# Operands laid out by the host instead of transposed on TensorE, in a three-stage fp32 kernel

**Profiler page.** One profiled execution on the slowest core, in us unless ns is written; L12 is line 12 of the kernel. 1 busy time (PEld: TensorE's weight loads), 2 busy tenths in 40 slices (PEclk: granted clock), 3 DMA queues, 4 the chain that ended last, 5 costly groups with the idle time before them and its releaser, 6 DMA issues.

```text
span 881.3 us, 15264 instructions
## 1 busy us (share of the span) xinstructions
PE 864.9 (98%) x5610; PEld 803.2 (91%) x5610; DVE 502.8 (57%) x1195; ACT 417.2 (47%) x767; POOL 33.0 (4%) x34
## 2 busy tenths in 40 slices
PE   6989999999999999999999999999999999999998
PEld 5869989999899999989999989898998989899996
DVE  3496674665747567474664828447380837438280
ACT  4463444344343444434344837446472737446371
POOL 4130000000000000000005000000000000000000
PEclk9999999999999999999999999999999999999999
DMA  9825614343143442242112011020302011020101
GB/s 265 222 35 131 144 50 110 107 107 93 30 104 94 107 94 55 79 94 95 54 54 79 31 59 44 36 78 1 102 1 77 37 47 54 36 77 0 48 0 60
DMA packets 106701, 65.90 MB, mean 75 GB/s; under 512 B 81490, under 2 KB 89706, under 8 KB 106668
## 3 DMA queue, kind: packets, MB, share of 16 engines
q1 hardware_dynamic: 106628, 65.45, 27.9%
q10 hardware_dynamic: 40, 0.01, 0.0%
HBM read 46.58 MB, written 18.87 MB: 74 GB/s over the span
## 4 chain that ended last, share of the span: by engine, by line
PE 94%; DVE 2%; DMA 2%; SPq 1%; ACT 0%; issue 0%; ACTq 0%
PE ps L366 47%; PE ps L562 22%; PE ps L386 11%; PE ps L323 4%; PE ps L345 4%; PE ps L359 2%; PE ps L480 2%; PE ps L335 2%; DMA kv_raw<-v_dram 1%; DMA work<-moe_w_out_dram 1%; DVE sq_xn L917 0%; SPq L175 0%; PE ps L466 0%; DVE ssq L898 0%; DVE ms L900 0%; DVE x_gated_split L927 0%
## 5 line engine op out<-in xcount | busy, mean ns | idle before, releaser
L366 PEld LDWEIGHTS ps<-x_gated_split,w_product_split 128*128 128x128 f32 x1536 | 204.3, 188 | 0.5
L366 PE MATMUL ps<-x_gated_split,w_product_split 128*128 128x288 f32 x1536 | 204.8, 294 | 0.0
L562 PE MATMUL ps<-w_in_split,v_hg_split 128*128 128x512 f32 x832 | 194.6, 389 | 0.0
L562 PEld LDWEIGHTS ps<-w_in_split,v_hg_split 128*128 128x128 f32 x832 | 155.7, 188 | 32.0
L1079 DVE SCALAR_TENSOR_TENSOR work<-work,const_cols 128x576 f32<-128x576 f32 x64 | 52.4, 819 | 151.2 <-ACT work L830 151.2
L366 PE MATMUL ps<-w_sp_split,v_hg_split 128*128 128x288 f32 x896 | 125.8, 297 | 0.0
L366 PEld LDWEIGHTS ps<-w_sp_split,v_hg_split 128*128 128x128 f32 x896 | 119.8, 188 | 0.0
L366 PE MATMUL ps<-x_gated_split,w_in_split 128*128 128x288 f32 x768 | 105.6, 296 | 0.0
L366 PEld LDWEIGHTS ps<-x_gated_split,w_in_split 128*128 128x128 f32 x768 | 102.4, 188 | 0.1
L386 PE MATMUL ps<-w_in_split,x_gated_split 128*128 128x512 f32 x384 | 92.9, 398 | 0.0
L386 PEld LDWEIGHTS ps<-w_in_split,x_gated_split 128*128 128x128 f32 x384 | 72.1, 191 | 14.8
(11 more groups left out here) (103 smaller groups left out, 907.2 us busy)
## 6 DMA issues: line engine op xcount, KB each, us to landing
gated_scratch<-work SPq DMA_DIRECT2D x32, 288.0 KB, 2.1
q_raw<-gated_scratch SPq DMA_DIRECT2D x8, 1152.0 KB, 5.5
kv_raw<-k_dram SPq DMA_DIRECT2D x32, 256.0 KB, 4.5
kv_raw<-v_dram SPq DMA_DIRECT2D x8, 1024.0 KB, 7.1
q_raw<-q_dram SPq DMA_DIRECT2D x32, 256.0 KB, 4.5
out_dram<-sq_xn SPq DMA_DIRECT2D x32, 256.0 KB, 2.0
work<-moe_w_in_dram SPq DMA_DIRECT2D x3, 1024.0 KB, 8.2
kv_raw<-moe_w_out_dram SPq DMA_DIRECT2D x1, 2048.0 KB, 8.4
```

Of the source, the lines that this page charges most:

```text
L366: last = pe.matmul(pair[bank][:, c, :], st, mo[:, c * HALF:(c + 1) * HALF], start=(n == 0), stop=(n == len(steps) - 1))
L562: last = pe.matmul(PS[:, ROW_BANK[i], :], x, wout2[:, w, f, :], start=(f == 0 and n == 0), stop=(f == FT - 1 and n == len(PASSES) - 1))
```

**Old kernel.**

- time, median of 3 runs: 882.77 us (882.76 to 883.62)
- span of the profiled execution: 881.3 us, 15264 instructions
- TensorE (PE) busy: 864.9 us (98%)
- VectorE (DVE), ScalarE (ACT), GpSimd (POOL) busy: 502.8, 417.2, 33.0 us
- chain of work that ended last: PE 94%, DVE 2%, DMA 2%
- PE busy from 0 to 6.40 us, and from 27.70 to 56.50 us: 0.00 us, and 24.30 of 28.80 us
- PE busy from 56.50 to 84.60 us, and granted clock: 27.97 of 28.10 us, 0.94
- PE busy from 84.60 to 180.80 us, and granted clock: 96.20 of 96.20 us, 1.00

**Computes.**

```python
kv  = np.einsum('bhsd,bhse->bhde', k, v)
out = np.einsum('bhsd,bhde->bhse', q, kv)                 # linear attention, per head 64 x 64
x   = out / sqrt(mean(out * out, -1) + 1e-06) * g_norm    # then heads are joined: x is (8, 576, 512)

h = np.maximum(x @ w_in, 0.0)                             # 512 -> 1024
u, v = h[..., :512], h[..., 512:]
v_n = (v - mean(v)) / sqrt(var(v) + 1e-06)
v_s = np.einsum('ts,bsd->btd', w_spatial, v_n) + b_spatial[None, :, None]
y = (u * v_s) @ w_out                                     # 512 -> 512

h = np.maximum(y @ w_in2, 0.0)                            # 512 -> 1024
c = conv over the sequence, 3 taps, one weight per channel (conv_w)
result = (h * sigmoid(c)) @ w_out2                        # 1024 -> 512
```

**Modification.** The host hands over q with the head dimension on partitions (`q_T`), w_out and w_spatial transposed, the convolution weights and g_norm as columns, and k and v with one long row for each partition. The tile `q_T` in SBUF, the transposes of q, w_out, w_spatial and the constants, and the copies that ScalarE made of them go. Low parts of w_spatial are now computed by GpSimd from SBUF. The first half of the product W runs over chunks j of the contraction, into four PSUM banks, each chunk as soon as its 128 rows of both operands are in and split.

```diff
 def load_kv(a):
-    km = kv_main[0].rearrange("p (j h d) -> p j h d", j=FULL, h=H)
-    for j in range(FULL):
-        src = k[a, :, 0:FULL * P, :].rearrange("h (p j) d -> p j h d", j=FULL)[:, j, :, :]
-        sp.dma_start(km[:, j, :, :], src).then_inc(s_kv_in, DMA)
-    sp.dma_start(kv_main[1].rearrange("p (h n) -> p h n", h=H),
-                 v[a, :, 0:FULL * P, :].rearrange("h (p j) d -> p h (j d)", j=FULL)).then_inc(s_kv_in, DMA)
...
+    sp.dma_start(KV[:, :, 0:FULL, :], kv_main_dram[a]).then_inc(s_kv_in, DMA)
+    sp.dma_start(KV[0:REST, :, FULL, :], kv_rest_dram[a]).then_inc(s_kv_in, DMA)
 def load_q(a):
-    for i in range(NT):
...
+    sp.dma_start(QR[:, :, :], q_T[a].rearrange("m p t -> p m t")).then_inc(s_q_in, DMA)
...
-sp.dma_start(wo_raw, w_out.rearrange("(j p) n -> p j n", p=P)).then_inc(s_wo_in, DMA)
-for c in (0, 1):
-    sp.dma_start(w2_raw[c], w[:, :, c * F1:(c + 1) * F1]).then_inc(s_w2_in[c], DMA)
+for j in range(MT):
+    sp.dma_start(wo_raw[:, j, :], w_out_T[j * P:(j + 1) * P, :]).then_inc(s_wo_in[j], DMA)
+    sp.dma_start(w2_raw[0][:, j, :], w2[:, j, 0:F1]).then_inc(s_w20_in[j], DMA)
+sp.dma_start(w2_raw[1], w2[:, :, F1:F2]).then_inc(s_w21_in, DMA)

 # tensor
-def q_transpose(a, i):
...
 def o_product(a, i):
-    pe.wait_ge(s_qT, a * NT + i + 1)
+    n = P if i < FULL else REST
     if i == 0:
+        pe.wait_ge(s_q_in, (a + 1) * DMA)
         pe.wait_ge(s_kvbd, a + 1)
     else:
         pe.wait_ge(s_sq, a * NT + i)
     for m in range(MT):
-        last = pe.matmul(PS[:, OB, m * P:(m + 1) * P], QT[:, i % 2, m * P:(m + 1) * P], kvbd[:, m, :],
+        last = pe.matmul(PS[0:n, OB, m * P:(m + 1) * P], QR[:, m, i * P:i * P + n], kvbd[:, m, :],
                          start=True, stop=True)
 def attend(a):
-    q_transpose(a, 1)
     o_product(a, 0)
     yield
-    q_transpose(a, 2)
     o_product(a, 1)
     x_transpose(a, 0)
     yield
...
 def body(b, ahead):
...
         v_product(b, i)
-        if first and i < 2:
-            sp_transpose(3 + i)
+        if first and i == 0:
+            o_product(0, 4)
+            x_transpose(0, 3)
...
-    if ahead:
-        q_transpose(b + 1, 0)
...
-pe.wait_ge(s_ident, 1)
-pe.wait_ge(s_wo_in, DMA)
 for j in range(MT):
+    pe.wait_ge(s_woT, j + 1)
+    pe.wait_ge(s_w2_lo0, j + 1)
     for i in range(MT):
-        last = pe.transpose(PS[:, j, i * P:(i + 1) * P], wo_raw[:, i, j * P:(j + 1) * P], ident[:, :])
-    last.then_inc(s_woT_p, 1)
+        for t, (x, w) in enumerate(PASSES):
+            last = pe.matmul(PS[:, i, :], woT[:, x, j, i * P:(i + 1) * P], w2[0][:, w, j, :],
+                             start=(j == 0 and t == 0), stop=(j == MT - 1 and t == 2))
+        if j == MT - 1:
+            last.then_inc(s_W, 1)
...
 w_product(0)
 w_product(1)
+kv_product(0)
 w_product(2)
+pe.wait_ge(s_ident, 1)
+o_product(0, 0)
 w_product(3)
-w_product(4)
-kv_product(0)
-for i in range(NT):
...                          # the transposes of q, with o_product(0, 0) and (0, 1)
-w_product(5)
-x_transpose(0, 0)
+o_product(0, 1)
+x_transpose(0, 0)
 o_product(0, 2)
-w_product(6)
 x_transpose(0, 1)
 o_product(0, 3)
-w_product(7)
-sp_transpose(0)
 x_transpose(0, 2)
-o_product(0, 4)
-sp_transpose(1)
-sp_transpose(2)
-x_transpose(0, 3)
 pe.wait_ge(s_win, MT)
 body(0, True)
```

More of the change, by code:

```diff
@@ L53, with build @@
 PASSES = [(HI, HI), (HI, LO), (LO, HI)]
-def build(nc, q, k, v, g_norm, w_in, w_sp, b_sp, w_out, w_in2, conv_w, w_out2, gated_dram, out):
+def build(nc, q_T, kv_main_dram, kv_rest_dram, consts, w_in, w_sp_T, b_sp, w_out_T, w_in2, w_out2, gated_dram, out):
     with ExitStack() as ctx:
@@ L88, in build @@
         hg_rest = [HG[:, :, FULL * P:FULL * P + P], XR[:, :].rearrange("p (f t) -> p f t", f=FT)]
[L91 to L95, removed]
+        KV = sb("kv_raw", [P, 2, NT, M])
+        QR = sb("q_raw", [P, MT, S])
+        gt_raw = QR[:, :, :]
         WK = sb("work", [P, 4480])
@@ L204, in _ @@
             sp.dma_start(wv_raw, w[:, :, F1:F2]).then_inc(s_win_in, DMA)
-            sp.wait_ge(s_kv, 1)
-            for i in range(NT):
[L207 to L210, removed]
+            sp.wait_ge(s_woT, MT)
+            sp.dma_start(wu_raw, w[:, :, 0:F1]).then_inc(s_winu_in, DMA)
+            sp.dma_start(sp_raw[:, 0:FULL, :], w_sp_T[0:FULL * P, :].rearrange("(j p) t -> p j t", p=P)).then_inc(s_sp_in, DMA)
+            for c in (0, 1):
+                sp.dma_start(sp_raw[c * REST:(c + 1) * REST, FULL, :], w_sp_T[FULL * P:S, :]).then_inc(s_sp_in, DMA)
             for r in (64, 96):
                 sp.dma_start(b_raw[r:r + 1, :], b_sp.rearrange("(a n) -> a n", a=1)).then_inc(s_b_in, DMA)
-            sp.wait_ge(s_woT_p, MT)
-            sp.dma_start(wu_raw, w[:, :, 0:F1]).then_inc(s_winu_in, DMA)
-            sp.wait_ge(s_qtp, NT)
+            sp.wait_ge(s_kv, 1)
+            load_kv(1)
+            sp.wait_ge(s_o, NT)
             load_q(1)
-            sp.wait_ge(s_sp_T, NT)
-            sp.wait_ge(s_b, 1)
-            load_kv(1)
             with sp.Fori(0, B - 2) as b:
@@ L299, in _ @@
                                    ALU.subtract).then_inc(s_winu, 1)
+            for j in range(NT):
+                pool.wait_ge(s_sp_hi, j + 1)
+                if j < FULL:
+                    pool.tensor_tensor(wsp[:, LO, j, :], sp_raw[:, j, :], wsp[:, HI, j, :].bitcast(F32),
+                                       ALU.subtract).then_inc(s_sp_lo, 1)
+                else:
+                    pool.tensor_tensor(wspB[0:REST, :], sp_raw[0:REST, j, :], wspA[0:REST, :].bitcast(F32),
+                                       ALU.subtract).then_inc(s_sp_lo, 1)
             for f in range(FT):
@@ L313, in kv_product, with o_product @@
                 pe.wait_ge(s_sq, a * NT)
-                km = kv_main[0].rearrange("p (j n) -> p j n", j=FULL)
-                vm = kv_main[1].rearrange("p (h j d) -> p j h d", h=H, j=FULL)
                 for hp in range(MT):
-                    h0 = hp * CH
+                    n = slice(hp * P, (hp + 1) * P)
                     for j in range(NT):
[L319 to L323, removed]
+                        last = pe.matmul(PS[:, OB, n], KV[:, 0, j, n], KV[:, 1, j, n], start=(j == 0), stop=(j == NT - 1))
                 last.then_inc(s_kv, 1)
-            def q_transpose(a, i):
+            def o_product(a, i):
+                n = P if i < FULL else REST
                 if i == 0:
[L328 to L338, removed]
-                pe.wait_ge(s_qT, a * NT + i + 1)
-                if i == 0:
+                    pe.wait_ge(s_q_in, (a + 1) * DMA)
                     pe.wait_ge(s_kvbd, a + 1)
@@ L350, in x_transpose @@
                 pe.wait_ge(s_norm, a * NT + i + 1)
[L351 to L357, removed]
+                pe.wait_ge(s_x, a * NT + i)
                 for m in range(MT):
@@ L481, in w_product @@
                                          start=(j == 0 and t == 0), stop=(j == MT - 1 and t == 2))
                 last.then_inc(s_W, 1)
-            def sp_transpose(j):
-                if j == 0:
-                    pe.wait_ge(s_sp_in, 2 * NT * DMA)
-                    pe.wait_ge(s_qT, NT)
-                if j == 2:
-                    pe.wait_ge(s_W_lo, 2 * MT)
-                if j >= 3:
-                    pe.wait_ge(s_sp_lo, j - 1)
-                for i in range(NT):
-                    n = P if i < FULL else REST
-                    src = KV[0:n, _sp_at(i) + j * P:_sp_at(i) + (j + 1) * P]
-                    dst = PS[:, _sp_bank(j) + i // FULL, (i % FULL) * P:(i % FULL) * P + n]
-                    last = pe.transpose(dst, src, ident[0:n, 0:n])
-                last.then_inc(s_sp_T, 1)
@@ L500, in _ @@
             w_product(0)
             w_product(1)
-            pe.wait_ge(s_const_in, (1 + CH) * DMA)
-            NR = K * FT + 1
-            pe.transpose(PS[:, TB, 0:NR], rows[:, :], ident[0:NR, 0:NR]).then_inc(s_const_T, 1)
+            kv_product(0)
             w_product(2)
+            pe.wait_ge(s_ident, 1)
+            o_product(0, 0)
             w_product(3)
-            w_product(4)
-            kv_product(0)
-            for i in range(NT):
-                if i == 0:
-                    pe.wait_ge(s_const, 1)
-                    pe.wait_ge(s_q_in, NT * DMA)
-                if i == 1:
-                    pe.wait_ge(s_woT, MT)
-                for m in range(MT):
-                    last = pe.transpose(PS[:, _q_bank(i), m * P:(m + 1) * P], QR[:, i, m * P:(m + 1) * P], ident[:, :])
-                last.then_inc(s_qtp, 1)
-                if i in (1, 3):
-                    o_product(0, i // 2)
@@ L692, in body @@
                     v_relu(b, i)
-                    if isinstance(b, int) and b == 0 and i < 2:
-                        sp_hi(3 + i)
+                    if isinstance(b, int) and b == 0 and i == 0:
+                        square(0, 4)
+                        x_hi(0, 3)
+                        root(0, 4)
                     if i:
@@ L699, in body @@
                     v_root(b, i)
```

(119 more changed lines are left out.)

149 lines of the change are left out of this document (49 added, 100 removed).

**Outcome.** Change in run time: -1.6%.

| | before | after |
|---|---|---|
| time, median of 4 runs | 882.76 us (882.54 to 883.62) | 868.96 us (866.86 to 869.62) |
| ratio | | 0.9842, 95% interval 0.983 to 0.9854 |
| span of the profiled execution | 881.3 us | 867.7 us |
| TensorE busy | 864.9 us | 844.2 us |
| first product of q with k-v, batch 0, starts at | 33.30 us | 32.97 us |

The account below looks back on a forecast made before the run. The prediction took TensorE to bound the kernel (busy 96.20 of 96.20 us after 84.60 us). The loop's 15.4 us plus the prologue's 10.3 made about 26, so 882.8 becomes 857 us, range 851 to 863.

Parts of the forecast that it names:

- 10.3 us had been forecast: Prologue: 5.9 us for W's earlier start and 5.4 for removed transposes, together 11.3, less about 1, leaves 10.3 us.
- 0.44 us of TensorE off for each of 35 tiles: First loop: q transposes hold the chain 0.44 us per tile; seven batches of five tiles after the first give 15.4 us.
- the x transpose would keep its slack of 0.5 us: First loop: VectorE finishes a tile before the transpose needing it; 0.98 us of slack becomes about 0.5.
- gaps would lower TensorE's clock: Prologue: tiles of batch 0 leave TensorE gaps that may lower its clock before the v products, as already before (0.94).
- about 1 us off: Prologue: deduction from 11.3 us for slow first matmuls of W (0.32 against 0.23 us) and a possibly lower clock.
- the way to 885 us: Batch 0: TensorE stays at 1.2 instead of 2.4 GHz, 27.97 us busy spent twice, 885 us; chance of slower 0.02.
- an earlier start of W: Prologue: W by chunks starts near 5.4 us instead of 11.33, worth 5.9 us.
- the transposes of w_spatial and of q for batch 0: Prologue: five transposes of 0.64 us and five of 0.44 us removed, 5.4 us more.
- the tiles of batch 0 would run at the pace of VectorE and ScalarE: Prologue: without w_spatial's transposes as padding, batch 0's tiles follow VectorE and ScalarE, leaving TensorE gaps; within about 1 us off.
- start near 5.4 us: Prologue: W's start estimated from a quarter of the w_out load (5.55 us after issue), then two splits of 0.6 us each.

**Why the first loop came out as forecast and the start did not.**

The main cause of the outcome: the change gained 13.8 us, where 26 was forecast, because the transposes of q left the loop over the batches, and all the rest of it gave nothing in sum. With q laid out by the host as the only change, the kernel took 868.52 us; with the whole change 868.96, and 13.5 of the 13.6 us between the two profiles lie behind the last u product of batch 0. Ahead of it 10.3 us had been forecast; but there, from the first product of q on, VectorE and ScalarE set the time, up to the first v product already before the change, and after it in batch 0 as well.

**The loop.** The forecast took 0.44 us of TensorE off for each of 35 tiles, 15.4 us, because TensorE never idles there. A batch takes 51.74 us instead of 53.80, that is 2.06 us for five tiles, or 0.41 each. Six full batches and the end of batch 0 gave 13.5 us. Of the 1.9 us that are missing, 0.9 belong to two transposes that lay ahead of the last u product of batch 0, where a new wait of 1.5 us for VectorE swallowed them, and 0.8 to six batches that gave 2.06 instead of 2.2 us. The forecast that the x transpose would keep its slack of 0.5 us and not wait held: TensorE waits for VectorE nowhere in the full batches.

**The clock.** The forecast feared that gaps would lower TensorE's clock, and took about 1 us off for that and the slow first matmuls together. The granted clock did fall, to 0.77 of full speed in the mean from 27.70 to 56.50 us; but it was back at 1.00 from 58 us on, so the way to 885 us did not come. What it cost was not measured by itself. The first v product took 4.70 us, and at the full clock, with W's products moved back between the tiles, 2.98; but it took 4.58 before the change too. Three x transposes took 1.11, 0.95 and 1.12 us instead of 0.66. By these durations I estimate that the clock explains at most 1.3 us of what is missing (0.1 and 1.2).

**The start: the step that failed.** The forecast gave 5.9 us for an earlier start of W and 5.4 us for the transposes of w_spatial and of q for batch 0, less 1, so 10.3 us. Everything up to the last u product of batch 0 gave 0.13 us. Two things were wrong in it.

First, the 5.4 us were priced as TensorE's time in a stage that TensorE does not set. The forecast said itself that the tiles of batch 0 would run at the pace of VectorE and ScalarE, and charged that to the clock alone. In the kernel before, the chain of waits between 34.5 and 55.8 us already runs almost only over VectorE and ScalarE: square, sum, root, five small operations, scaling, one tile after another. TensorE was busy for 24.30 us of the 28.80 from 27.70 to 56.50 us, which looked like a bound and was filling. With GpSimd's subtractions cut down there, which leaves TensorE, ScalarE and VectorE the same instructions, the kernel before took 875.91 us, 6.7 less; 4.0 of that came up to the first v product, and most of the rest because that product ran at the full clock (2.99 us instead of 4.58). With the transposes of q alone gone, five of them (2.2 us by the forecast's price) brought the first v product 0.3 us. With the whole change TensorE's waits grew from 5.8 to 13.0 us.

Second, the earlier start of W was 4.9 us and not 5.9, and it was spent before the chain began. W was forecast to start near 5.4 us, a quarter of the 5.55 us load and two splits of 0.6 us after its issue. These terms come to 3.3 us and not 5.4 (0.75 for the issue, 1.4 and 1.2), and a quarter of an operand took 3.71 us to land, not a quarter of the time of the whole. W started at 6.44 us, against 11.33 before. The new program then does seven products of W ahead of the first product of q, where the old one did five; so that product started at 32.97 us, and before at 33.30. With the k-v product first, and three W products put back between the tiles, it started at 26.82 us and the kernel took 863.61 us, 5.4 less than with the whole change as it was.

**What made the chain longer for what it had to do.** The first v product did come 3.0 us earlier, with one x transpose moved behind it, and the 3 us were lost in batch 0: 35.5 us to the last u product instead of 32.6. The change put the low part of a tile ahead of the next tile's normalisation on VectorE, so that each tile waits for the transpose and the split of the one before: 6.2 and 6.0 us from one x transpose to the next. With the old order of these two alone a step took 4.2 and 4.6 us and the kernel 865.63 us, 3.3 less. And the change gave GpSimd the low parts of w_spatial. While GpSimd subtracts, a VectorE operation on 8 elements or on 1 takes 1.02 to 1.26 us here instead of 0.15 to 0.22. With those subtractions cut to 8 columns the kernel took 865.00 us, 4.0 less. This effect is older than the change: with the subtractions for w_in cut in the kernel before, it took 875.91 us, 6.7 less than 882.6, and with both cut in the changed kernel 857.86.

The Trainium skill, "SBUF — State Buffer", section "Who interferes with whom", says that VectorE and GpSimd share one pair of ports as an exclusive lock, that a VectorE instruction with two inputs in SBUF contends with a GpSimd instruction that reads SBUF, that a tensor_scalar can enter the two-port modes, where it contends too, and that a reduction or an instruction with a single such input outside these modes does not. The trace agrees where two inputs are in SBUF: r·r, the scaling of a tile, and in batch 0 the product of two columns for v stretch (to 1.05, 1.69 and 1.19 us). The factor behind r·r·m, a tensor_scalar with one input in SBUF, stretches as well (1.17 to 1.26 us); which mode it ran in the trace does not tell. In the kernel before, beside a pair of subtractions from 48.98 to 51.73 us, the low part of x, whose other input is in PSUM, and the sum kept their 0.74 and 0.67 us. In the changed kernel the operation that began at 37.05 us, beside a pair of subtractions from 36.98 to 39.65 us, ended at 38.27, where by the pair's mean of 1.33 us the first of them ends.

What stays open: the waits that are left with GpSimd cut (5.2 us before the x transposes), the sum of the gains in one kernel, and what two further moves of the change cost by themselves, the fourth x transpose behind the first v product and the split of the bias row at the end of batch 0, ahead of the copies of k-v for which TensorE waits 1.5 us.

**What to carry to other kernels.**

Price a removed TensorE operation by the chain of waits of its own stage, not by its busy share: where the chain runs over VectorE, even an engine that is busy for 84% of the time (24.30 of 28.80 us here) can be filling, and what goes from it turns into waits. Follow what is gained past the next mark, too: 3.0 us won at the first v product were lost by the last u product. An earlier start of one product is worth something only if what begins the longest chain starts earlier as well, so that chain comes first and the independent products go into its gaps (5.4 us here). And work put on GpSimd is not free while VectorE runs a chain of tiny operations on the critical path: a pair of subtractions took the low part of a tile and the normalisation of the next from 2.4 to 4.3 us here.

**What the runs showed of the hardware that had not been expected.**

- In the changed kernel a VectorE operation of 0.15 to 0.22 us took 1.02 to 1.26 us beside a GpSimd subtraction of 1.33 to 1.43 us, with 8 elements for each row and with 1 alike, and one on 512 elements 1.69 instead of 0.69. So the loss is about 1 us for each that meets a subtraction: eleven of them on the chain of waits, 10.8 us together. Cutting the 13 subtractions to 8 columns took 11.1 us off the time, which includes a first v product of 3.00 instead of 4.70 us at the higher clock.
- TensorE's granted clock was 0.53 on average between 46 and 56.5 us, where it was busy for 6.64 of 10.5 us, and four 128x128 transposes took 1.12 us instead of 0.66; so it ran mostly at its lower level, 1.2 of 2.4 GHz. It was at that level already at 40.25 us, for an x transpose of 1.11 us that came after a wait of 2.61 us; from 36 to 46 us TensorE was busy for 4.46 of 10 us. With the normalisation put ahead of the split the same transpose, after the same wait of 2.61 us, took 0.66 us. The row of that window, kernel after:

```profile
46.00:56.50 10.50, 6.64 (x24) 5.68 (x25) 8.10 (x16) 4.62 (x10) 3.84 (x4) 0.53 0.00 0
```

- The first 48 matmuls of W took 12.83, 13.03, 13.20, 13.64 and 14.04 us in five runs with the same instructions there; the kernel after, whose trace has the 14.04, ranged over 2.8 us in its four runs.
